# The first loop's VectorE work placed anew in a fused recurrence and two-layer MLP kernel

## What was changed

The plan of the first loop moves six of its operations by a half-step; four of the weight splits in that loop come one or two steps later. The row sums of cycle 2 and their root, the state sum of chunk 1, and the second half of the first down weight's low split move from the first loop into the opening. The norms of cycle 2 come at half-step 2 instead of 5. SyncE issues the loads of weight pieces 2 and 3 later and those of v and k rows of chunk 1 before them.

```diff
--- before.py
+++ after.py
@@ -47,9 +47,9 @@
 
 
 Plan = namedtuple("Plan", "inverse turned x_even kk_even gx_even kk_odd blocks ks_even fd_even y_even ks_odd fd_odd y_odd squares sums root norms")
-FIRST_PLAN = Plan(9, 10, 11, 5, 13, 8, 12, 13, 15, 18, 20, 22, 25, 26, 27, 28, 30)
+FIRST_PLAN = Plan(8, 10, 11, 6, 13, 9, 12, 14, 16, 18, 20, 22, 25, 26, 27, 28, 29)
 LATER_PLAN = Plan(2, 4, 4, 5, 7, 8, 9, 10, 12, 15, 18, 20, 23, 22, 24, 26, 28)
-STATE_AT, LATE_SUMS, LATE_ROOT, LATE_NORMS = 1, 2, 3, 5
+LATE_NORMS = 2
 NORMS_AT = 26
 
 
@@ -207,7 +207,7 @@
         fs = slice(f0, f0 + KF2 // 2)
         pieces.append(([(raw_wo[:, fs], wo2[:, fs, :])], [(raw_wo[:, f], m2.wo[0][:, f], m2.wo[1][:, f]) for f in range(f0, f0 + KF2 // 2)]))
     NPIECES = len(pieces)
-    HIGH_AT = {1: 2, 2: 3, 4: 4, 5: 5, 8: 6, 10: 7}
+    HIGH_AT = {1: 2, 2: 3, 5: 4, 6: 5, 9: 6, 12: 7}
 
     def his_before(i):
         return sum(len(pieces[j][1]) for j in range(i))
@@ -421,12 +421,13 @@
             load_q(1)
             load_swapped(1)
             load_piece(1)
+            load_v(1)
+            sp.wait_ge(s.g_done, 1)
             load_piece(2)
+            load_kn(1)
+            place_last_heads(0)
             sp.wait_ge(s.ssq_ready, 3)
             load_piece(3)
-            load_v(1)
-            load_kn(1)
-            place_last_heads(0)
             load_v(2)
             load_k(2)
             load_k_late(2)
@@ -978,10 +979,6 @@
                 if a > LAST:
                     return
                 ca, cb, at = 2 * a, 2 * a + 1, plan_of(i)
-                if i == 0 and h == STATE_AT:
-                    take_su(1)
-                if i == 0 and h == LATE_SUMS:
-                    sums(2)
                 if i == 0 and h == LATE_NORMS:
                     norms(2)
                 if h == at.inverse:
@@ -1063,13 +1060,14 @@
             take_blocks(1)
             first_take_qk(0, 0)
             scale_v(1)
+            sums(2)
             take_fd(0)
             first_take_qk(1, 6, (0,))
             take_su(0)
             first_take_qk(1, 6, (1,))
             take_ks(1)
             take_fd(1)
-            split_low(1, 0, 2)
+            split_low(1, 0, FC)
             dve.wait_ge(s.y_done, 2)
             dve.wait_ge(s.y_ready, 3)
             nc.vector.tensor_copy(x_parts[half(1, HD), :, :, 1, :], y_parts[half(1, HD)]).then_inc(s.y_late, 1)
@@ -1079,8 +1077,8 @@
                     dve.wait_ge(s.x_hi, KD * i + k + 1)
                     nc.vector.tensor_tensor(d.x_lo[:, k, :], d.x_raw[:, k, :], d.x_hi[:, k, :].bitcast(F32), ALU.subtract).then_inc(s.x_ready, 1)
 
+            take_su(1)
             split_x(0)
-            split_low(1, 2, FC)
 
             for n in range(UPS + LAG):
                 i, f = n // KF1, n % KF1
@@ -1231,8 +1229,6 @@
                 if h == at.x_even:
                     take_x(ca, 4)
                     keep_left(ca)
-                if i == 0 and h == LATE_ROOT:
-                    root(2)
                 if h == at.squares and i + 3 <= LAST:
                     square_rows(i + 3)
                 if h == at.gx_even:
@@ -1267,6 +1263,7 @@
             take_x(1, 3)
             keep_left(1)
             take_g(1, 3)
+            root(2)
             split_high(1)
             first_take_y()
             load_kg(4)
```

## The computation

```python
k_n = k / (norm(k) + 1e-06)
for t in range(S):
    y[t] = q[t] @ state
    v_old = state^T @ k_n[t]
    state = state + beta[t] * outer(k_n[t], v[t] - v_old)
x = y as (3072, 384)
h = maximum(x @ w_in, 0);  x = (h * h) @ w_out            # 384 -> 2048 -> 384
out = maximum(maximum(x @ w1, x @ w2), x @ w3) @ w_out2   # 384 -> 768 -> 384
```

## Where the time went without the edit

| | before |
|---|---|
| time, median of 3 runs | 884.62 us (883.27 to 884.9) |
| profiled execution: its own time, span | 880.17 us, 878.4 us |
| TensorE matmul busy | 835.2 us (95%) |
| VectorE busy | 453.1 us (52%) |
| ScalarE busy | 304.4 us (35%) |
| GpSimd busy | 253.0 us (29%) |

### One profiled run, no edit

How to read it: one execution, slowest core, us unless ns; L and a number is a source line. 1 busy time by engine, 2 the same in 40 slices (tenths; PEclk the granted TensorE clock), 3 DMA queues, 4 the chain that set the end, 5 groups by cost and what they waited for, 6 DMA issues and landing times.

```text
span 878.4 us, 22513 instructions
## 1 busy us (share of the span) xinstructions
PE 835.2 (95%) x9941; PEld 701.6 (80%) x9941; DVE 453.1 (52%) x677; ACT 304.4 (35%) x605; POOL 253.0 (29%) x362
## 2 busy tenths in 40 slices
PE   3587999999999999999999999999999999999998
PEld 3475778778887888788878888878989898888988
DVE  8967887756665666565544444343232332413231
ACT  6734544343344334432442345322212121211211
POOL 4288289139603960396000008210000000000000
PEclk9999999999999999999999999999999999999999
DMA  7919242224222422232112260120201101020101
GB/s 187 235 46 199 46 128 79 56 92 113 63 44 86 115 62 47 62 78 67 44 51 67 69 175 1 55 73 0 72 1 38 35 18 55 1 72 1 37 0 37
DMA packets 44081, 59.45 MB, mean 68 GB/s; under 512 B 8464, under 2 KB 28176, under 8 KB 43984
## 3 DMA queue, kind: packets, MB, share of 16 engines
q1 hardware_dynamic: 41808, 53.99, 23.3%
q10 hardware_dynamic: 2176, 4.03, 1.7%
HBM read 47.28 MB, written 9.44 MB: 65 GB/s over the span
## 4 chain that ended last, share of the span: by engine, by line
PE 89%; DVE 6%; ACT 1%; issue 1%; DMA 1%; ACTq 0%; SPq 0%; POOL 0%; DVEq 0%; POOLq 0%
PE psum L75 27%; PE psum L79 25%; PE psum L76 25%; PE psum L659 2%; PE psum L699 2%; PE psum L653 1%; PE psum L554 1%; PE psum L597 1%; PE psum L607 1%; DVE sol_f L118 1%; PE psum L580 1%; PE psum L602 1%; DMA kz_first<-in_kT 1%; DVE x_lo L1080 1%; DVE relu L112 1%
## 5 line engine op out<-in xcount | busy, mean ns | idle before, releaser
L1091 DVE TENSOR_TENSOR sq<-relu 128x512 f32<-128x512 f32 x96 | 75.8, 790 | 125.6 <-ACT relu L1298 125.2
L79 PE MATMUL psum<-x_lo,wb 128*128 128x512 f32 x324 | 126.1, 389 | 0.0
L76 PE MATMUL psum<-x_hi,wb 128*128 128x512 f32 x324 | 126.1, 389 | 0.0
L75 PE MATMUL psum<-x_hi,wb 128*128 128x512 f32 x324 | 126.0, 389 | 0.0
L75 PE MATMUL psum<-x_hi,win 128*128 128x512 f32 x288 | 115.7, 402 | 7.7 <-DVE win L900 3.1
L1298 ACT ACTIVATE relu<-psum 128x512 f32<-128x512 f32 x96 | 57.3, 597 | 188.7 <-PE psum L79 188.5
L75 PE MATMUL psum<-sq_hi,wout 128*128 128x512 f32 x288 | 115.3, 400 | 1.9 <-DVE sq_lo L1096 1.0
L79 PE MATMUL psum<-x_lo,win 128*128 128x512 f32 x288 | 113.1, 393 | 1.8 <-DVE x_lo L1080 1.6
L76 PE MATMUL psum<-x_hi,win 128*128 128x512 f32 x288 | 112.8, 392 | 0.0
L76 PE MATMUL psum<-sq_hi,wout 128*128 128x512 f32 x288 | 112.4, 390 | 0.0
L79 PE MATMUL psum<-sq_lo,wout 128*128 128x512 f32 x288 | 112.3, 390 | 0.0
(11 more groups left out here) (134 smaller groups left out, 1274.6 us busy)
## 6 DMA issues: line engine op xcount, KB each, us to landing
qa<-in_qT SPq DMA_DIRECT2D x24, 192.0 KB, 4.0
v_t<-in_vn SPq DMA_DIRECT2D x12, 384.0 KB, 3.2
nz<-in_kn SPq DMA_DIRECT2D x24, 192.0 KB, 4.6
x2T<-x SPq DMA_DIRECT2D x6, 768.0 KB, 4.2
x_raw<-x2T SPq DMA_DIRECT2D x6, 768.0 KB, 4.5
out_dram<-o_t SPq DMA_DIRECT2D x24, 192.0 KB, 1.9
kz<-in_kT SPq DMA_DIRECT2D x22, 192.0 KB, 3.7
raw_wb<-in_w SPq DMA_DIRECT2D x18, 192.0 KB, 4.5
```

The costliest lines, as they stand in the source:

```text
L75: nc.tensor.matmul(out, lhs_hi, rhs_hi, start=first, stop=False)
L76: nc.tensor.matmul(out, lhs_lo, rhs_hi, start=False, stop=False)
L79: return nc.tensor.matmul(out, lhs_hi, rhs_lo, start=False, stop=last)
L1091: nc.vector.tensor_tensor(d.sq[:], d.relu[:], d.relu[:], ALU.mult).then_inc(s.sq_ready, 1)
```

## A guess before measuring

TensorE was taken to bound the kernel (95% busy), with VectorE late just after the opening. Sum: 4.7 + 0.9 - 0.3 = 5.3 us, from 884.6 to 879.3 us, range 877.0 to 882.4.

## Timing with the edit

The kernel now needs 0.63% more time.

The changed kernel took 890.0 us (median of 7 runs, 885.65 to 891.64), the kernel before in the same comparison 883.27 us. The ratio is 1.0063, 95% interval 1.0043 to 1.0083: 0.6% slower, where 0.6% faster was forecast. The profiled execution of the changed kernel took 890.0 us (span 888.2 us), that of the kernel before 880.17 us (span 878.4 us). The latter lies under every one of the 48 timed runs of the kernel before in this study (880.95 to 886.08 us), and 2.4 to 3.3 us under its three medians (882.58 to 883.43 us), so about 3 us of the difference between the two traces are not the change's.

The account below looks back on a forecast made before the run.

Parts of the forecast that it names:

- the split of the second weight tile holds TensorE up: Just after the opening: VectorE delivers this split late, and TensorE stood 3.1 us until it was done.
- taking 5.57 us out of VectorE's queue frees it: From 80 to 90 us: rest of the weight split (1.89 us), state sum (1.94) and row sums (1.74) move into opening gaps.
- the split would release TensorE at 83 us instead of 89.7: Early first loop: with the multiplication by the norms moved behind it, the second weight split releases TensorE at 83 us, not 89.7.
- 4.7 us of idle time: Between 80 and 90 us: TensorE's idle time of 4.71 us returns, not the whole 6.5 us, as its own work then bounds.
- 0.9 us of clock: Stretches around the wait: granted clock of 0.96 and 0.87, worth up to 1.7 us; about half, 0.9 us, expected back.
- 0.3 us charged for the opening: Gap before the 67.69 us row: the state sum nearly fills it, behind a longer weight split; 0.3 us charged.
- TensorE is nearly full, so the lead should last to the end: After the freed stretch: TensorE is nearly full, so the 5.3 us gain should last to the end.
- the later loads share the DMA: Slower-side risk: later weight load shares the DMA with the placing of the last heads; about 3 us lost.
- the y product, two half-steps behind its correction, would wait: Slower-side risk, first loop: y product follows its correction by two half-steps instead of three; about 3 us lost.

## Looking back

### Why the prediction was wrong

**The main cause.** The change bundles a gain of about 0.65% with two losses of together about 1.2% (0.88 and 0.28%); another 0.12% (two of the moved half-steps), which the intervals do not separate from nothing, makes up the 0.63%. The gain is the VectorE work moved into the opening and the few half-steps that go with it (the norms, the inverse and the two k k^T): with only these left of the change the kernel took 877.85 us against 883.43 us before, ratio 0.9935 (0.9915 to 0.9955). The larger loss is that four weight splits come one or two steps later in the first loop. With the old order of loads, putting all four back brought the kernel from 885.49 us (ratio 1.0035 to before) to 879.08 us (0.9947): 0.88%, and the intervals lie clear of each other. The smaller is the later weight loads: putting these alone back brought the changed kernel from 890.0 us (1.0063, 1.0043 to 1.0083) to 885.49 us (1.0035, 1.0023 to 1.0046): 0.28%. These two intervals overlap at their ends, but with the last split back at its old step the same change gave 0.32% (886.31 us, 1.0039, to 883.07 us, 1.0007).

**That the split of the second weight tile holds TensorE up, and that taking 5.57 us out of VectorE's queue frees it: right.** TensorE's wait of 3.1 us for that split is gone, and from the relu of the loop's step 0 to that of step 4 it takes 17.74 us instead of 22.26 (15.87 us with the loads and the last split put back, in a trace whose granted clock there was 1.00; in the changed kernel's it was 0.50 from 75 to 80 us). The estimate that the split would release TensorE at 83 us instead of 89.7 was too good: it ended at 88.95 us, which is 4.5 us earlier when both are counted from the relu of step 0, where the prediction had 6.7 (its text says 6.5).

**The size, 4.7 us of idle time and 0.9 us of clock less 0.3 us: close for the moved work alone, in part by luck.** 5.3 us were forecast, and with the moved work and little else the ratio of 0.9935 is 5.7 us. But 1.9 us of that come from the end of the first loop, which the sum does not name, so about 3.8 us are left for all that it does. At that end VectorE, before the change, did the norms (160.68 to 162.75 us) between the square of step 15 and the low part of the next cycle's x, which then started at 162.79 us, and TensorE waited 1.64 us for it. Now the norms come a half-step earlier and the low part starts right behind the square; from the relu of step 13 to that of step 16 it takes 12.25 to 12.28 us in the four kernels with the earlier norms and the last split at its old step, and 14.17 and 14.19 us in the two with the old norms. How the 3.8 us divide among idle time, clock and the opening can't be told apart here. The 0.3 us charged for the opening is of the right size: TensorE waited 0 to 0.9 us for the low part of the first x in the six kernels with the moved state sum, and not at all in the two without.

**"TensorE is nearly full, so the lead should last to the end": this step failed.** It read TensorE's fullness in the old order of the other engines' queues, and the change rearranges these too. The prediction priced what leaves VectorE's queue, and put the later places of the four weight splits at nothing without following where each lands. They cost 0.88%, about 7.8 us:

- The split of the third down piece moved from step 5 to step 6, where ScalarE also does three copies for the recurrence (1.19, 1.21 and 1.27 us). Its 1.76 us then stand before the next relu, and TensorE waits 1.3 us. VectorE's part of it follows at step 7 and takes 3.20 us there (2.38 us at step 6 before the change). With the splits back, TensorE's waits for that relu and, in the y product, for the masked q k^T are gone, and from the relu of step 6 to that of step 13 the trace is 2.6 us shorter.
- The split of the last down piece moved from step 10 to step 12, and VectorE ends it at 166.68 us, behind row sums of 1.74 us; the product that needs it waits 2.76 us. With it alone back at step 10 the kernel took 886.31 us, 0.24% less, which the intervals do not separate from nothing; with the loads in the old order as well, the same step took off 0.28%.
- Together: with the loads in the old order, the last split back gave 883.07 us (ratio 1.0007), and the other three back 879.08 us (0.9947). The traces show 2.6 of the 5.3 us between these two; where the rest goes is open.

**That the later loads share the DMA: named as a risk, at the wrong transfer.** The risk was put at the placing of the last heads. Those land as fast as before (2.2 us, 2.3 before). What collides is the load of k rows on ScalarE's DMA queue at 89.70 us: it lands in 7.2 us while weights are still coming in (the DMA was busy for 0.82 of 90 to 98 us), and in 4.3 us with the old order of loads alone put back (0.50 of that time). TensorE waits 3.3 us for it, then runs its next products at half the clock. The granted clock was 0.50 (1.2 GHz) from 98 to 104 us, after a wait in which TensorE did nothing, and nine matmuls came 0.43 us apart instead of 0.23: another 1.8 us. With the k k^T itself (2.05 instead of 1.48 us) that is the 5.7 us by which the trace is longer there; by the ratios the loads cost 2.5 us, so other executions of the changed kernel, which ran from 885.65 to 891.64 us, presumably lose less. The Trainium skill's page "DMA: Bandwidth & Descriptors", section "Queues, rings and completion order", says that a DMA engine takes turns between the queues that have work, packet by packet; the longer landing beside a busy second queue agrees with it, and does not prove it. Nor is the wait a matter of the loads alone. Before the change the same rows took 6.6 us and nobody waited, since TensorE came to the product that needs them 14.2 us after the one that frees their tile; now it would come after 7.8 us. With the kernel before and only the loads in the new order they took 7.3 us, the wait was 1.1 us, and the kernel took 883.55 us against 882.58, within its uncertainty. And with the old order of loads and the faster start of the loop, TensorE still waited 1.0 and 1.2 us in two of four traces, though the rows landed in 4.7 and 5.1 us. The gain at the loop's start used up the slack, and the later loads made the transfer too long for what was left.

**That the y product, two half-steps behind its correction, would wait: right in kind, about 3 us was too much.** It waited 0.4 to 0.6 us in two traces, 2.3 us in one, and not in the changed kernel's own. Moving the products before it (k_s and f_d of the even chunk) back by their half-step as well brought 0.12%, which the intervals do not separate from nothing.

**Still open.** The relu of step 0 came at 71.15 us in the trace before and at 73.68 to 76.54 us in seven others, three of them with the new loads and four with the old ones. That trace had drawn a good opening: its granted clock, 0.994 over the whole run, was reached by one and exceeded by none of the 41 runs of the same kernel beside the experiments (0.977 to 0.994). With the new loads and without the moved work the relu came at 73.68 us, with it at 74.88 and 74.11. Single traces can't say what the moved work costs there; the total of 877.85 us says that it is less than it saves. The "issue" waits at rows of small matmuls (0.3 to 5.4 us, in all traces) were not traced to a cause. Nor was it tried which of the three earlier splits weighs most.

### What to carry to other kernels

A slot in a schedule is priced on every engine that works in it: a weight split has a ScalarE half and a VectorE half, and moving it by one step can put either in front of the operation that the bottleneck needs next. When a stretch is made faster, list the transfers and pieces that were just in time for its old end; each needs its own check, since a delay that cost little before may cost more afterwards: TensorE waited 1.1 us for k rows that took 7.3 us to land in the old plan, and 3.3 us for rows that took 7.2 us in the new one. And take a bundle apart before dropping it: inside this 0.63% loss was a 0.65% gain.

### What was not expected of the hardware

The granted clock of the opening differs between executions of the same instructions. From 10 to 30 us it was 1.00 in the trace before, and 0.61 to 0.87 in the seven others; the 0.61 and the 0.87 are from kernels with the same opening program, with the old order of loads and the moved work. A clock of 0.50 of full speed is 1.2 GHz, the lower of the two levels. TensorE had been busy for 8.1 to 9.6 of these 20 us in all of them, waiting in between, among others for k rows and for VectorE. The Trainium skill's page "TensorE: Matmul & The Clock Gate", section "Part 1: The HAM clock gate", says that one kernel meets different numbers of slow matmuls from run to run; the traces agree. Its advice not to fit a model to one such count holds here for comparing two traces: the openings of two executions of the same opening program came to the relu of step 0 at 74.88 and 74.11 us.

The same wait can also cost differently. TensorE waited 2.76 us for the last down piece's split both in the changed kernel and in that with the loads alone put back. In the first the granted clock stayed at 1.00 (163 to 170 us). In the second it was 0.77 from 160 to 165 us, and the matmuls behind the wait came 0.43 us apart instead of 0.23; from the relu of step 13 to that of step 16 it took 16.87 us, against 15.32.
